# Attention into a routed expert layer: value product in bursts, output tiles in row halves, and another order of the first loads and splits

### Which function is being tuned?

```python
# attention: B, H, S, D = 4, 8, 576, 64
scores = q @ k.T / sqrt(D)                                   # (B, H, S, S)
x = log1p(|i - j|) / log1p(max(i, 1))
bias = relu(x[..., None] @ w1 + b1) @ w2                     # hidden 32, one bias plane per head
attn = softmax(scores + bias); out = attn @ v
x = out.transpose(0, 2, 1, 3).reshape(B * S, H * D)          # 2304 x 512
# experts: 8, hidden 1024, two of them per row
noisy = x @ w_gate + softplus(x @ w_noise) * noise
out[row] += weight * (relu(x[row] @ w1[e]) @ w2[e])          # for the two largest of noisy
```

### What was edited?

- `pv` runs two fifths, two fifths and one fifth of a head's value product. At a step with two fifths the scores of the next tile and the transposes go ahead of it: qk, qk, flip, pv, flip in place of two times qk, pv, flip.
- An output tile is no longer turned with four transposes of 128 partitions, but in pieces of one row half (64 partitions): 8 transposes, or 4, issued between the transposes of the short row tile. A batch has 8 such pieces, one behind every head, where it had 6 tiles; each row half is stored by itself, one head apart.
- The tables of the bias stage are loaded ahead of the other constants, on both queues. The first hidden steps of ScalarE stand ahead of its work on the reciprocals.
- The high and low parts of head 0 are made on VectorE behind the hidden steps; GpSimd makes those of head 1 after that. Some constants for the routing are made on GpSimd behind the attention.
- In the last two bias groups VectorE makes all four hidden steps. The first scores wait for two fewer bias evictions.

```diff
-PVAT = {kt: (kt,) for kt in range(NU)}
+PVAT = {0: (0, 1), 2: (2, 3), 4: (4,)}
...
+def piece_half(i):
+    return 1 - i % 2
+def piece_tiles(i):
+    return (0, 1) if i < 2 else (2,)
...
 # SyncE
-            sp.dma_start(cst[:, :], consts).then_inc(p_loaded, 16)
-            sp.dma_start(r8raw[:, :], rcp8).then_inc(p_loaded, 16)
             for x in range(GQ):
                 ...
+            sp.dma_start(cst[:, :], consts).then_inc(p_loaded, 16)
+            sp.dma_start(r8raw[:, :], rcp8).then_inc(p_loaded, 16)
+            sp.dma_start(w2blk[:, :], w2b).then_inc(w2_loaded, 16)
...
 # TensorE
+            def piece(b, g, i, dst):
+                a = piece_half(i)
+                for k, c in enumerate(piece_tiles(i)):
+                    for j in range(4):
+                        at = (k * 4 + j) * D
+                        yield nc.tensor.transpose(dst[0:XT, at:at + D], OT[part(a), g * 4 + j, c * XT:(c + 1) * XT],
+                                                  ident[part(a), part(a)])
...
             for t in range(TILES):
                 qk(t)
-                if t >= VLAG and (t - VLAG) % NU in PVAT:
-                    pv((t - VLAG) // NU, PVAT[(t - VLAG) % NU])
+                kts = PVAT.get((t - VLAG) % NU, ()) if t >= VLAG else ()
+                if len(kts) > 1:
+                    qk(t + 1)
+                    flip(t - LT)
+                if kts:
+                    pv((t - VLAG) // NU, kts)
...
-                if t >= LT:
+                if t >= LT and len(kts) < 2:
                     flip(t - LT)
-                    if xtile_with(t - LT):
-                        xtile(*xtile_with(t - LT))
...
 # VectorE
-                for c in range(GS - 1):
+                for c in range(GS if g >= GROUPS - ALONE else GS - 1):
...
+            nc.vector.tensor_copy(qh[0][:, 0:S], qraw[0][:, :]).then_inc(qh_done, 1)
+            nc.vector.tensor_copy(kh[0][:, :], kraw[0][:, :]).then_inc(kh_done, 1)
+            nc.vector.tensor_tensor(ql[0][:, 0:S], qraw[0][:, :], qh[0][:, 0:S].bitcast(F32), ALU.subtract).then_inc(q_split, 1)
+            nc.vector.tensor_tensor(kl[0][:, :], kraw[0][:, :], kh[0][:, :].bitcast(F32), ALU.subtract).then_inc(k_split, 1)
...
 # GpSimd
-            for n in range(2):
-                high(n)
-                qlow(n)
-                klow(n)
-            pool.wait_ge(bev_done, GROUPS)
+            pool.wait_ge(q_split, 1)
+            pool.wait_ge(k_split, 1)
+            high(1)
+            qlow(1)
+            klow(1)
+            pool.wait_ge(bmm_done, GROUPS)
```

More of the change, by code:

```diff
@@ L83, in groups_through, with steps_through @@
     return sum(x <= u for x, _ in GROUP)
+ALONE = 2
+def steps_through(g):
+    return (GS - 1) * (g + 1) + max(0, g + 1 - (GROUPS - ALONE))
 TILES = B * H * NU
@@ L103, in banks, with piece_with @@
     return (0, 1) if u < NU - 1 else (n % 2,)
-def xtile_with(t):
+def piece_with(t):
     n, u = divmod(t, NU)
-    if u < NU - 1 or n % H in (0, 4) or n < 5:
+    if u < NU - 1 or n < 5:
         return None
     b, at = divmod(n - 5, H)
-    return b, at - (at >= NX)
+    return (b,) + divmod(at, 4)
+def piece_half(i):
+    return 1 - i % 2
+def piece_tiles(i):
+    return (0, 1) if i < 2 else (2,)
 def bank_order(bank):
@@ L120, in bank_order @@
             order.append(("p", t))
-        if xtile_with(t) and bank not in banks(t):
-            order.append(("x",) + xtile_with(t))
-    return order
+        if piece_with(t) and bank not in banks(t):
+            order.append(("x",) + piece_with(t))
+    return order + ([("x", B - 1, 0, 3)] if bank == 0 else [])
 ORDER = [bank_order(i) for i in range(2)]
@@ L131, in uses, with xbank @@
     return ORDER[bank].index(e)
-def xbank(b, u):
-    return [("x", b, u) in o for o in ORDER].index(True)
+def xbank(b, g, i):
+    return [("x", b, g, i) in o for o in ORDER].index(True)
 def build(nc, qT, kT, v, rtab, pcol, rcp8, w1c, b1c, w2b, wg, noise, mw1, mw2, consts, out, xs):
@@ L317, in build @@
         c2_loaded = sem("c2_loaded")
+        w2_loaded = sem("w2_loaded")
         rw_done = sem("rw_done")
@@ L344, in build @@
         x_done = sem("x_done")
-        x_stored = sem("x_stored")
+        x_stored = [sem(f"x_stored{i}") for i in range(2)]
         xz_stored = sem("xz_stored")
@@ L390, in x_rows, with piece_rows @@
             return dst[:, c], bank[0:XT, :].rearrange("p (h a d) -> p a h d", h=4, a=2)
-        CONSTS = 16 * (2 * GQ + 3)
+        def piece_rows(g, i, bank):
+            cs, a = piece_tiles(i), piece_half(i)
+            at = a * NX + cs[0]
+            return (xnat[0:XT, at:at + len(cs), g * 4 * D:(g + 1) * 4 * D],
+                    bank[0:XT, 0:len(cs) * 4 * D].rearrange("p (c e) -> p c e", c=len(cs)))
+        CONSTS = 16 * (2 * GQ + 2)
         CONSTS2 = 16 * 3
@@ L431, in _ @@
             load_qk(1)
+            for half in range(2):
+                sp.dma_start(wgs[:, :, half * 16:(half + 1) * 16],
+                             wg.rearrange("p (c e) -> p c e", c=H)[:, :, half * D:half * D + 16]).then_inc(c2_loaded, 16)
+            sp.dma_start(wnoise[:, :, :], noise.rearrange("p (t e) -> p t e", t=NT)).then_inc(c2_loaded, 16)
             for g in range(GROUPS):
@@ L438, in _, with store_x @@
                     .then_inc(bst_moved[g % NB], 16)
[L441 to L445, removed]
-                    sp.wait_ge(x_done, NX)
-                for half in range(2):
-                    sp.dma_start(xs[b * S + half * HALF:b * S + (half + 1) * HALF, :].rearrange("(t p) c -> p t c", p=XT),
-                                 xnat[0:XT, half * NX:(half + 1) * NX, :]).then_inc(x_stored, 16)
+            def store_x(b, a):
+                if b < B - 1:
+                    pieces = [(1, i) for i in range(4) if piece_half(i) == a]
+                else:
+                    pieces = [(0, i) for i in range(4) if piece_half(i) == a]
+                    sp.wait_ge(x_done, NX)
+                for g, i in pieces:
+                    bank = xbank(b, g, i)
+                    sp.wait_ge(t_done[bank], uses(bank, ("x", b, g, i)) + 1)
+                sp.dma_start(xs[b * S + a * HALF:b * S + (a + 1) * HALF, :].rearrange("(t p) c -> p t c", p=XT),
+                             xnat[0:XT, a * NX:(a + 1) * NX, :]).then_inc(x_stored[a], 16)
             sp.wait_ge(zero_done, 1)
@@ L461, in _ @@
                         sp.dma_start(out[z * ZR:(z + 1) * ZR, :], zeros[0:ZR, :]).then_inc(xz_stored, 16)
-                if n % H == 5 and n > H:
-                    store_x(n // H - 1)
+                if n % H in (5, 6) and n > H:
+                    store_x(n // H - 1, 6 - n % H)
             def load_expert(i, e):
@@ L473, in _ @@
             load_expert(0, 0)
-            store_x(B - 1)
+            store_x(B - 1, 1)
+            store_x(B - 1, 0)
             sp.wait_ge(wexp_done, 1)
@@ L511, in _ @@
             mm.then_inc(r8_moved, 1)
-            pe.wait_ge(c_loaded, CONSTS)
+            pe.wait_ge(w2_loaded, 16)
             for g in range(GROUPS):
-                for i in range(2):
-                    pe.wait_ge(hid_done[i], (GS - 1, 1)[i] * (g + 1))
+                pe.wait_ge(hid_done[0], steps_through(g))
+                if g < GROUPS - ALONE:
+                    pe.wait_ge(hid_done[1], g + 1)
                 if g >= NPB:
@@ L525, in _ @@
                 mm.then_inc(bmm_done, 1)
-            pe.wait_ge(c2_loaded, CONSTS2)
-            pe.wait_ge(bev_done, GROUPS)
             def part(half):
                 return slice(half * D, (half + 1) * D)
+            ahead = set()
             def qk(t):
+                if t in ahead or t >= TILES:
+                    return
+                ahead.add(t)
                 n, u = divmod(t, NU)
@@ L539, in qk @@
                     pe.wait_ge(ttr_done, t - 1)
+                else:
+                    pe.wait_ge(bev_done, GROUPS - 2 + t)
                 for i, (qq, kk) in enumerate(((qh, kh), (ql, kh), (qh, kl))):
@@ L556, in flip @@
                         pe.wait_ge(t_done[bank], uses(bank, ("p", t)))
-                for kt in range(NU):
[L558 to L563, removed]
+                if u < NU - 1:
+                    for kt in range(NU):
+                        for half in range(2):
+                            mm = nc.tensor.transpose(pt[half][:, kt * D:(kt + 1) * D], E[t % ER][part(half), kt * P:(kt + 1) * P],
+                                                     ident[part(half), part(half)])
+                            if kt == NU - 1:
+                                mm.then_inc(t_ready[half], 1)
+                    return
+                steps = iter(())
+                if piece_with(t):
+                    b, g, i = piece_with(t)
+                    bank = 1 - n % 2
+                    pe.wait_ge(ot_done, b * H + (g + 1) * 4)
+                    pe.wait_ge(t_done[bank], uses(bank, ("x", b, g, i)))
+                    steps = piece(b, g, i, pt[bank])
+                moved = None
```

(114 more changed lines are left out.)

### What does the profiler show before the change?

The page is one execution under the profiler, slowest core; times in us unless marked ns, Lnnn a source line. Parts: engine busy times, 40 slices in busy tenths (PEclk is TensorE's granted clock), DMA queues, the critical chain, the costliest instruction groups (busy, mean ns, idle before and its releaser), DMA issues.

```text
span 858.0 us, 18369 instructions
## 1 busy us (share of the span) xinstructions
PE 794.0 (93%) x6558; PEld 614.7 (72%) x6558; DVE 502.0 (59%) x1201; ACT 391.9 (46%) x824; POOL 384.0 (45%) x439
## 2 busy tenths in 40 slices
PE   3986999999999999249999999999999999999994
PEld 1335665666666665249899899898898998988983
DVE  5987888888888885883533524435336235344310
ACT  3996777777777774413423323234224123232200
POOL 4006888788787872053232432342333324412212
PEclk9998999999999999669999999999999999999998
DMA  6786343353343235244262470461643714712122
GB/s 137 205 229 147 100 117 89 93 154 87 98 142 100 83 114 210 59 131 189 50 169 103 75 245 12 77 231 33 129 157 56 213 49 73 246 14 37 14 25 37
DMA packets 51174, 97.16 MB, mean 113 GB/s; under 512 B 12640, under 2 KB 21472, under 8 KB 51104
## 3 DMA queue, kind: packets, MB, share of 16 engines
q1 hardware_dynamic: 39920, 74.55, 28.5%
q0 software_dynamic: 10320, 21.41, 13.6%
q10 hardware_dynamic: 864, 0.29, 0.2%
HBM read 65.07 MB, written 20.53 MB: 100 GB/s over the span
## 4 chain that ended last, share of the span: by engine, by line
PE 85%; DVE 4%; DMA 4%; ACT 2%; issue 2%; POOL 1%; SPq 1%; POOLq 0%; DVEq 0%; ACTq 0%
PE ps L704 26%; PE po L719 24%; PE po L599 12%; PE ps L542 8%; PE pt L560 8%; PE pt L548 3%; DMA out_rows<-ys,iscat 2%; PE ps L522 1%; ACT work L1052 1%; ACT work L1045 1%; DVE work L760 1%; PE po L522 1%; DVE ohlo L940 1%; DMA w2blk<-in_w2b 1%; DMA qraw<-in_qT 1%
## 5 line engine op out<-in xcount | busy, mean ns | idle before, releaser
L704 PE MATMUL ps<-xT,whi 128*128 128x320 f32 x1024 | 176.1, 309 | 1.0 <-ACT xT L1152 1.0
L719 PE MATMUL po<-whi,hT 128*128 128x512 f32 x640 | 162.5, 398 | 0.0
L1163 ACT ACTIVATE hT<-ps 128x320 fp32r<-128x320 f32 x128 | 56.0, 437 | 231.8 <-PE ps L704 231.8
L704 PEld LDWEIGHTS ps<-xT,whi 128*128 128x128 f32 x1024 | 156.2, 187 | 1.8 <-issue 1.2
L987 DVE SCALAR_TENSOR_TENSOR hT<-ps,hT 128x320 fp32r<-128x320 f32 x128 | 62.9, 492 | 153.0 <-ACT hT L1163 153.0
L1228 POOL TENSOR_SCALAR work<-work,rcp 128x576 f32<-128x576 f32 (+1 forms) x160 | 118.2, 748 | 51.2 <-DVE rcp L788 51.2
L719 PEld LDWEIGHTS po<-whi,hT 128*128 128x128 f32 x640 | 118.1, 188 | 26.9
L1267 POOL DMA_INDIRECT out_rows<-ys,iscat x40 | 68.5, 1712 | 133.3 <-DMA out_rows<-ys,iscat 75.3
L775 DVE CUSTOM_DVE_ANT_0 ns<-ps,slab 128x576 f32<-128x576 f32 (+1 forms) x160 | 120.8, 756 | 11.3 <-PE ps L542 11.1
L1069 ACT ACTIVATE work<-ns,nmax 128x576 f32<-128x576 f32 (+1 forms) x160 | 122.6, 766 | 3.8 <-DVE nmax L775 3.3
L560 PEld LDWEIGHTS pt<-cst,work 64*128 64x128 f32 x1440 | 62.7, 139 | 73.9 <-issue 42.8
(11 more groups left out here) (132 smaller groups left out, 986.2 us busy)
## 6 DMA issues: line engine op xcount, KB each, us to landing
wraw<-in_mw SPq DMA_DIRECT2D x64, 512.0 KB, 9.5
slab<-work SPq DMA_DIRECT2D x36, 288.0 KB, 3.7
qraw<-in_qT SPq DMA_DIRECT2D x64, 144.0 KB, 2.8
vs<-in_v SPq DMA_DIRECT2D x32, 160.0 KB, 2.6
out_rows<-zeros SPq DMA_DIRECT2D x32, 152.0 KB
kraw<-in_kT SPq DMA_DIRECT2D x64, 72.0 KB, 2.5
x_rows<-xnat SPq DMA_DIRECT2D x8, 576.0 KB, 5.3
wrow<-w_rows,iscat POOLq DMA_INDIRECT x40, 2.4
```

Source lines behind the costliest of these rows:

```text
L704: mm = nc.tensor.matmul(bank, w1s[i][pw][:, c, f * P:(f + 1) * P], xT[px][:, c, half * HB:(half + 1) * HB], start=j == 0 and c == 0, stop= ...
L719: mm = nc.tensor.matmul(po[:, (i + t) % 2, :], hT[px][:, c, t * P:(t + 1) * P], w2s[i][pw][:, c, :], start=j == 0 and c == 0, stop=j == 2 ...
```

### What were the times without the change?

| | before |
|---|---|
| time of the profiled execution | 859.82 us |
| span in its trace | 858.0 us |
| TensorE busy | 794.0 us (93%) |
| VectorE busy | 502.0 us |
| ScalarE busy | 391.9 us |
| GpSimd busy | 384.0 us |

### What was predicted before the run?

TensorE was taken to bound attention, and VectorE's hidden steps the bias stage. From 863.25 us, 14 us came off for attention and 7 us for the start, giving 842 us, range 832 to 852.

### What happened to the run time?

Faster: a run takes 3.5% less time than it did.

The changed kernel takes 832.9 us (median of 4 runs, 830.88 to 835.3) against 863.84 us before (4 runs, 860.11 to 866.22). The ratio is 0.9647 with a 95% interval of 0.9603 to 0.9691: faster by 3.5%. The forecast was 842 us with a range of 832 to 852, so the direction held, the median lies 0.9 us inside the lower end of the range, and about 9 us more came than was forecast. The profiled execution took 833.52 us.

The account below looks back on a forecast made before the run.

Parts of the forecast that it names:

- The bursts: Attention, TensorE: fewer switches between kinds of matmul save 0.32 us a head, plus an estimated 0.1 to 0.2 us.
- merged values: Attention, TensorE: two value steps in a row take 1.12 us, one alone 0.64; two mergings save 0.32 us a head.
- merged scores: Attention, TensorE: running the scores of two tiles together saves an estimated 0.1 to 0.2 us more a head.
- The output tiles: Attention, TensorE: 64-row transposes cost under half of a 0.57 us output tile, saving some 0.2 us a head.
- the size of the gain in attention: Attention, TensorE: 0.6 to 0.7 us for each of 32 heads, about 20 us, of which 14 us were taken.
- the discount: Attention: VectorE and GpSimd above 90% busy and a less even flow leave 14 us of about 20 us.
- The start: Bias stage: 4 to 5 us from late groups' pace, about 2 us from tables, some given back; 7 us taken.
- Late tables: Start of the bias stage: loading the tables first gives about 2 us more.

### Why was the prediction right, and where it missed?

**What the time came from.** The main cause is the order of TensorE's work in attention, which was its bound: value products in bursts of two fifths, with the scores and transposes of two tiles together. Two tiles with a fifth of the value product each took 3.08 us of TensorE's time, and with both fifths in one burst between two sets of transposes 2.75 us; a head with nothing added fell from 7.67 to 7.19 us. With the bursts alone undone the kernel took 850.42 us against 832.9 us: 17.5 us of the 30.9 us. With the output tiles alone turned as before, in four transposes of 128 partitions, it took 842.84 us, 10 us more; with the new start alone it gained 2.5 us.

Why the burst is cheaper is in part argued. Scores and transposes work on 64 rows of the array and the value product on 128, and TensorE now goes from the one to the other twice in two tiles and not four times. But changes between kinds of matmul of any sort fell as well, from six to four, and no run held the one and changed the other. For the rows speaks the old output tile: its transposes are of the same kind as those ahead of it, only on 128 rows, and it took 0.71 us of a step where its transposes have 0.57 us in the chain. The Trainium skill, "TensorEngine Tiling (Array Packing)", Tiling Modes, Key Properties, says that changing the tiling mode, and not just the tile, drains TensorE. By that rule, the trace agrees: with two changes of mode fewer, two tiles take 0.33 us less.

**The bursts: right in kind, too small in size, and near for a bare head by luck.** The forecast took 0.32 us a head from merged values and 0.1 to 0.2 us from merged scores, 0.42 to 0.52 us together. A bare head lost 0.48 us, but as the difference of two terms that the forecast had otherwise: two bursts save 0.33 us each, 0.65 us a head, and in the second one TensorE waits 0.16 us. There the ten transposes take 0.49 us of the chain (0.33 us in the first burst), as they start 0.10 us behind the end of VectorE's eviction of the set before them, here and in the next three heads alike:

```profile
90.65 0.49 DVE L870 COPY work<-pt 128x320 f32<-128x320 f32 x1
91.24 0.53 PE L602 MATMUL pt<-cst,work 64*128 64x64 f32 x10
```

Over a batch of eight heads, with the old output tiles in place, the bursts gave 66.9 - 62.0 = 4.9 us, 0.6 us a head, more than the bare head shows.

**The output tiles: right in kind, too small.** The forecast was 0.2 us a head. With output tiles of 128 partitions put back, a batch of eight heads took 1.9 us more with the bursts in, and without the bursts the new pieces gave 2.7 us: 0.24 to 0.34 us a head. A tile had cost 0.71 us and not only the 0.57 us of its four transposes: the scores behind it took 0.60 us of the chain in place of 0.45 us, which the forecast did not count. A piece of one row half has no such second part, and half of the pieces work on the row half that the short tile's transposes leave free, and run beside them: there eight transposes add 0.13 us and four add nothing, against 0.44 and 0.22 us on the same half. With a piece's transposes issued behind those of the short tile the kernel took 834.66 us and a batch 60.2 us, as good as unchanged, but the rows show them running side by side all the same.

**The step that missed most: the size of the gain in attention.** The forecast counted about 20 us of TensorE time, took 6 us off since VectorE and GpSimd would be above 90% busy, and kept 14 us. Measured with the same start, from the first to the last bias-and-maximum step of VectorE, attention went from 260.4 to 235.9 us with the old start, and from 264.6 to 240.0 us with the new one: 24.5 us both times. What was too small is the count ahead of the discount, by the two terms above: 0.65 and 0.34 us a head come to 1.0 us, not 0.6 to 0.7. The discount itself was not empty. Bursts and pieces would give 8 x 0.65 + 2.7 = 7.9 us a batch by themselves, and together gave 66.9 - 60.1 = 6.8 us; the 1.1 us between, 4 us over four batches as an estimate, is of the kind of the wait above. But the busy share does not tell its size. VectorE was busy for 92.40 and GpSimd for 92.37 of 100 us in the changed kernel. When the values were merged but scores and transposes not drawn ahead, VectorE was less busy, 81.73 us, and TensorE idled for 4.8 us of 100 us behind VectorE's eviction of the transposes; the kernel took 855.02 us. What decides is whether the bank is free when TensorE comes back to it. The change keeps the wait short, as it puts 1.12 us of values or two tiles' scores between two sets of transposes.

**The start: near at the first scores, too large at the end.** The forecast took 7 us. The first scores came 5.4 us sooner. Late tables were a small part: the first multiplication by the loaded weights began at 8.50 us against 9.14 us, 0.6 us where I had put 2 us. The larger part, by the rows and not tried by itself, is that GpSimd's splits no longer run beside VectorE's hidden steps: from 11 to 20 us such a step took 927 ns before and 517 ns after. The Trainium skill, "SBUF — State Buffer", Who interferes with whom, has VectorE (in the modes that use both of its ports) and GpSimd take turns at a shared port pair, the one that comes second waiting for a whole instruction; the 927 ns beside GpSimd and 511 ns later in the same kernel, without it, agree with that.

But the gain was mostly given back. With the new start the stretch from the first to the last bias-and-maximum step is 4.2 us longer without bursts and pieces (264.6 against 260.4 us), and 4.1 us longer with them. Head 3 began only 3.0 us sooner in the profile of the changed kernel, and with the new start alone 1.2 us sooner; that kernel took 858.55 us against 861.5 us, ratio 0.9972 (0.9952 to 0.9991), about 2.5 us. GpSimd waits for the q of head 2, which is loaded behind the last bias transfers (3.29 us in the changed kernel), and the early heads run partly at the low clock level. What the start adds on top of bursts and pieces stays loosely known: without it the kernel took 836.67 us, with an interval that overlaps.

**The sum.** Attention gave 24.5 us where 14 us were taken, and the start, by the kernel with that alone, about 2.5 us where 7 us were taken. The two misses have opposite signs, so 842 us came nearer to 832.9 us than its terms were, and that the median lies inside the range, by 0.9 us, is partly luck. The profiled executions differ by 26.3 us, the medians by 30.9 us; before the change single executions took 859.82 to 866.22 us, and the profiled one was the fastest of them.

### What carries over to other kernels?

Read from the profile what a whole stretch of matmuls costs in each order, from start to start as well as in the chain, and order TensorE's work so that it goes less often between matmuls on 64 and on 128 rows. Give small transposes the row shape of their neighbours, and where it can be had the row half that these leave free. Merge only where something at least as long as the eviction still stands between two uses of one bank: the same merging placed otherwise cost 22 us here. Do not take off for coupling by the busy shares alone; look for the bank or buffer that will be late. Ask of a gain at the start which load the third unit of work waits for, before counting it at the end.

### What did the runs show of the hardware that was not expected?

Transposes on different row halves of TensorE ran side by side: with a piece's transposes issued behind those of the short tile, the first of them still started at 158.05 us, ahead of the last three of the short tile (from 158.10 us). And a start that comes sooner also met the low clock level for longer. The busy time by stretch (columns as above), in this order before, after, and with the start alone:

```profile
60.00:100.00 40.00, 32.21 (x387) 20.74 (x379) 30.32 (x90) 27.87 (x68) 26.66 (x36) 0.91 0.53 134
```

```profile
60.00:100.00 40.00, 33.15 (x387) 24.30 (x387) 31.84 (x96) 27.77 (x69) 33.07 (x44) 0.83 0.52 125
```

```profile
60.00:100.00 40.00, 33.88 (x359) 23.17 (x359) 29.64 (x90) 25.70 (x64) 31.02 (x41) 0.74 0.47 113
```

The mean granted clock there is a mix of 1.2 and 2.4 GHz: 0.91 before, 0.83 after, 0.74 with the start alone. Ahead of the drop TensorE had been waiting in part: after, from 62 to 68 us, it was busy for 2.05 of 6 us, and the clock fell within them (0.81); before it was busy for 3.48 us there and kept the high level (1.00), which fell only between 74 and 80 us (0.86), where TensorE was busy for 3.31 of 6 us. In the chain after, a burst of eight value matmuls in this part took 2.11 us at 80.83 us, and 1.12 us at 84.57 us. That may be one more place where the start's gain went; it was not tried by itself.
